# Sparse attention and sticky expert routing: units by batch, three batches routed on their own, twelve shared early tiles

**Profiler page.** One profiled execution on the slowest core, in us unless ns is written; L12 is line 12 of the kernel. 1 busy time (PEld: TensorE's weight loads), 2 busy tenths in 40 slices (PEclk: granted clock), 3 DMA queues, 4 the chain that ended last, 5 costly groups with the idle time before them and its releaser, 6 DMA issues.

```text
span 993.9 us, 16220 instructions
## 1 busy us (share of the span) xinstructions
PE 790.1 (79%) x3938; PEld 454.3 (46%) x3939; DVE 761.8 (77%) x1620; ACT 510.2 (51%) x1057; POOL 334.0 (34%) x561
## 2 busy tenths in 40 slices
PE   3766667676577686658889889888878999999996
PEld 1444344444354454435555555555454444444442
DVE  7999999999999999999999999999954101111110
ACT  3576566576666666447777667777740111111111
POOL 1244344244334334334544444544422111111101
PEclk7677776767857666677999999999999999999999
DMA  3180101000010104010245146154235154545500
GB/s 124 69 356 0 51 1 50 15 36 17 33 49 0 49 0 145 1 50 21 86 168 226 57 185 238 46 228 187 92 113 212 42 203 191 203 188 191 209 23 28
DMA packets 17642, 103.98 MB, mean 105 GB/s; under 512 B 2654, under 2 KB 5214, under 8 KB 13472
## 3 DMA queue, kind: packets, MB, share of 16 engines
q1 hardware_dynamic: 11424, 58.33, 15.7%
q10 hardware_dynamic: 2304, 33.56, 8.6%
q0 software_dynamic: 3840, 11.28, 3.3%
HBM read 93.72 MB, written 10.75 MB: 105 GB/s over the span
## 4 chain that ended last, share of the span: by engine, by line
DVE 40%; PE 29%; issue 24%; DMA 3%; ACT 2%; DVEq 2%; POOL 0%; ACTq 0%; POOLq 0%; SPq 0%
DVE top L1006 21%; DVE work L1014 14%; PE ps L701 10%; PE ps L706 10%; DMA w_sb<-in_w 2%; PE ps L541 1%; PE ps L533 1%; DVEq L202 1%; PE ps L422 1%; PE ps L690 1%; PE ps L412 1%; PE ps L451 1%; DVE rinv L977 1%; DVE top L1029 1%; DVE work L1033 1%
## 5 line engine op out<-in xcount | busy, mean ns | idle before, releaser
L1006 DVE MAX8 top<-work 128x8 f32<-128x576 f32 x423 | 304.6, 836 | 0.2 <-DVE gates L1104 0.2
L422 PE MATMUL ps<-id_sb,p_sb 128*128 128x128 f32 x720 | 137.3, 335 | 167.7 <-ACT p_sb L790 167.7
L1014 DVE MATCH_REPLACE8 work<-top,work 128x576 f32<-128x576 f32 x282 | 215.0, 834 | 0.0
L1349 POOL TENSOR_TENSOR p_sb<-s_sb,p_sb 128x576 f32<-128x576 f32 x143 | 203.2, 1421 | 33.5 <-ACT p_sb L783 25.0
L422 PEld LDWEIGHTS ps<-id_sb,p_sb 128*128 128x128 f32 x720 | 103.7, 175 | 207.6 <-issue 207.6
L783 ACT ACTIVATE p_sb<-s_sb,edge 128x576 f32<-128x576 f32 x143 | 110.3, 773 | 117.7 <-POOL edge L1344 117.7
L1241 DVE TENSOR_SCALAR moe<-ps 128x512 f32<-128x512 f32 x30 | 20.8, 692 | 191.0 <-PE ps L701 191.0
L1344 POOL TENSOR_SCALAR edge<-top 128x1 f32<-128x1 f32 x143 | 31.4, 219 | 367.2 <-DVE top L1006 354.3
L412 PE MATMUL ps<-qk_sb 64*128 64x288 f32 (+1 forms) x640 | 135.9, 560 | 7.1 <-DMA qk_sb<-in_qk 4.1
L798 ACT ACTIVATE pT_sb<-ps 128x640 f32<-128x640 f32 x144 | 101.3, 703 | 76.8 <-PE ps L422 76.7
L451 PE MATMUL ps<-pT_sb,v_sb 128*64 128x64 f32 (+5 forms) x1152 | 121.2, 373 | 8.9 <-ACT pT_sb L798 8.9
(11 more groups left out here) (162 smaller groups left out, 784.1 us busy)
## 6 DMA issues: line engine op xcount, KB each, us to landing
w_sb<-in_w SPq DMA_DIRECT2D x16, 2048.0 KB, 10.3
w_sb<-in_w ACTq DMA_DIRECT2D x16, 2048.0 KB, 11.0
qk_sb<-in_qk SPq DMA_DIRECT2D x15, 864.0 KB, 4.5
v_sb<-in_v SPq DMA_DIRECT2D x16, 320.0 KB, 2.8
x_dram<-x_sb SPq DMA_DIRECT2D x2, 1024.0 KB, 4.9
x_dram<-x_sb SPq DMA_DIRECT2D x2, 768.0 KB, 4.6
qk_sb<-in_qk SPq DMA_DIRECT2D x2, 432.0 KB, 3.5
x_dram<-x_sb SPq DMA_DIRECT2D x2, 256.0 KB, 2.4
```

Of the source, the lines that this page charges most:

```text
L422: mm = pe.transpose(ps[:, bank + c // 4, (c % 4) * P:(c % 4 + 1) * P], p_at(n % GROUP)[:, c * P:(c + 1) * P], id_sb[:, :])
L1006: dve.max(top[:, par, j, rnd, :], src).then_inc(chain, 1)
L1014: dve.match_replace(work[:, j, :], top[:, par, j, rnd, :], src, NEG).then_inc(chain, 1)
L1349: pool.tensor_tensor(p_at(j)[:, 0:S], s_at((GROUP * k + j) % RING), p_at(j)[:, 0:S], ALU.subtract).then_inc(added, 1)
```

**Timings so far.**

| | us |
|---|---|
| runs | 995.67, 997.14, 999.27 (median 997.14) |
| the profiled execution | 995.75, span 993.9 |
| TensorE busy | 790.1 (79%) |
| VectorE busy | 761.8 (77%) |
| ScalarE busy | 510.2 (51%) |
| GpSimd busy | 334.0 (34%) |
| moved | 103.98 MB, 105 GB/s over the span |

**Reference program.**

```python
scores = scale * np.matmul(q, k.transpose(0, 1, 3, 2))
kth = np.partition(scores, -top_k, axis=-1)[..., -top_k:-top_k + 1]
scores = np.where(scores >= kth, scores, -1000000000.0)      # then softmax, @ v
for b in range(B):
    prev_e = -1
    for s in range(S):
        fresh_e = int(np.argmax(logits[b, s]))
        if s == 0 or local_gate[b, s] < 0.5:
            e = fresh_e
        else:
            e = prev_e if prev_e >= 0 else fresh_e
        prev_e = e
        h = np.maximum(x[b, s] @ w1[e], 0.0)
        out[b, s] = p[e] * (h @ w2[e])
```

**Change tried.**

- A unit is now two heads of one batch (PAIRS = H // 2), so a batch is complete after every second round. In the ninth tile of a unit the two heads' last 64 rows stand above each other; `turn_back` uses two matmuls for it, and logits are kept per unit tile and summed over the heads when a batch is routed. All rounds are written out; there is no hardware loop in attention.
- Batches 0, 1 and 2 are routed on their own in rounds 2, 4 and 6. There are 20 columns (four batches of five blocks) where there were 18. The code of a batch is one row of 576; ScalarE turns it into resets, one scan (add, then min) carries the expert, `ids` turns the row back to columns, and ranks are products with a triangle and with ones in place of the second scan.
- An early tile holds the first 64 tokens of two experts: 12 tiles, four for each batch, 11 of them inside attention. Each product of such a tile is two matmuls with 64 result rows each, one per expert. It needs both experts' weights, so both buffers are reloaded for every tile: w1 of both after chunk 1, w2 of both after chunk 3.
- The planner spreads a batch's four tiles from group 4 of its routing round to group 1 of the next one.
- The last batch is routed alone after attention, and ranks of what is left of the first three are added. The table of tiles is made on VectorE.
- x shares one tensor with the weights: in the last stage the even experts stand where x stood. Expert 0 is loaded by SyncE when x has been written out, expert 1 by ScalarE in the course of the last early tile.
- x is written to DRAM by batch, with three transfers in place of two.

```diff
-PAIRS = B // 2
-UNITS = PAIRS * H
+PAIRS = H // 2
+UNITS = B * PAIRS
+BLOCKS = FULL + 1
+COLS = B * BLOCKS
+LANE = P // 2
+ROUNDS_E = B - 1
+TER = E // 2
+EARLY = ROUNDS_E * TER
+NT = (TOKENS - ROUNDS_E * LANE + E * (P - 1)) // P
+SURE = (TOKENS - ROUNDS_E * E * LANE) // P
...
         def early_parts():
-            at = [(q, j) for q in range(FROM, STEPS - 1) for j in range(SLOTS)][1:]
-            parts = [("turn", 0)] + [(c, t) for t in range(LAST) for c in range(CHUNKS)]
             table = {}
-            for n, part in enumerate(parts):
-                table.setdefault(at[n * len(at) // len(parts)], []).append(part)
+            for b in range(ROUNDS_E):
+                start, last = 2 * GROUPS * b + FROM, b == ROUNDS_E - 1
+                stop = (STEPS - 1, 0) if last else (2 * GROUPS * (b + 1) + 1, 1)
+                at = [(q, j) for q in range(start, STEPS) for j in range(SLOTS) if (q, j) < stop]
+                parts = [("turn", TER * b)] + [(c, t) for t in range(TER * b, TER * (b + 1) - last) for c in range(CHUNKS)]
+                for n, part in enumerate(parts):
+                    table.setdefault(at[n * len(at) // len(parts)], []).append(part)
...
+            sp.wait_ge(x_out, 16 * 3 * (B + 1))
+            load_w1(sp, 0, XAT, w_first)
+            load_w2(sp, 0, XAT + DC * F, w_first)
...
+            def ids(bank, at):
+                for j in range(BLOCKS):
+                    n = LEFT if j == FULL else P
+                    mm = pe.matmul(ps[0:n, bank, at + j:at + j + 1], placed[0:1, j * P:j * P + n], id_sb[0:1, 0:1],
+                                   start=True, stop=True)
...
             def early_first(t, half, bank=6, chunks=range(DC)):
-                at = t % 2 * DC * F + half * 512
                 for c in chunks:
-                    mm = pe.matmul(ps[:, bank, :], xT_sb[:, t % 2, c, :], w1_sb[:, at + c * F:at + c * F + 512],
-                                   start=c == 0, stop=c == DC - 1)
+                    for s in range(2):
+                        o, at = slice(LANE * s, LANE * s + LANE), w1_at(s, c) + half * 512
+                        mm = pe.matmul(ps[o, bank, :], xT_sb[:, t % 2, c, o], w_sb[:, at:at + 512],
+                                       start=c == 0, stop=c == DC - 1)
...
             def early_part(c, t):
+                    for s in range(2):
+                        load_w1(act, 2 * ((t + 1) % TER) + s, w1_at(s), ew1_in)
...
+                    if t < LAST:
+                        for s in range(2):
+                            load_w2(act, 2 * ((t + 1) % TER) + s, w2_at(s), ew2_in)
+                    else:
+                        load_w2(act, 1, DC * F, w_in)
...
+            seen = COLS - BLOCKS
+            pe.wait_ge(left_ready, 1)
+            ranks(ps[:, 1, 0:seen * E], slice(0, seen))
             early_first(LAST, 1, 4, range(0, 3))
+            pe.wait_ge(code_ready, B)
+            code_row(2)
...
+            def early_routes(b, k, rnd):
+                c = slice(b * BLOCKS, (b + 1) * BLOCKS)
                 if (k, rnd) == (2, 0):
+                    dve.wait_ge(lg_added, BIAS + 2 * GROUPS * (b + 1))
+                    choose(b)
                 elif (k, rnd) == (2, ROUNDS - 1):
+                    dve.wait_ge(reset_ready, b + 1)
+                    dve.tensor_tensor_scan(placed[:, :], reset[:, :], code_of(6), 0.0, ALU.add,
+                                           ALU.min).then_inc(placed_ready, 1)
+                elif (k, rnd) == (3, 0):
+                    owners(b, 6, 0)
+                    weigh(b)
+                elif (k, rnd) == (3, 1):
+                    dve.wait_ge(ranks_ps, b + 1)
...
-            with dve.Fori(1, ROUND0) as r:
+            for r in range(1, UNITS // 2):
                 largest(r, False)
```

More of the change, by code:

```diff
@@ new lines, in ranks @@
+            def ranks(out, cols, more=False):
+                every = ones[:, 0:1].to_broadcast([P, P])
+                n = cols.stop - cols.start
+                mm = pe.matmul(out, tri[:, :], own[:, cols, :], start=True, stop=n == 1)
+                out = out.rearrange("p (c e) -> p c e", e=E)
+                if more:
+                    mm = pe.matmul(out, every, left[:, :].unsqueeze(1).to_broadcast([P, n, E]), start=False, stop=False)
+                for c in range(n - 1):
+                    mm = pe.matmul(out[:, c + 1:n, :], every,
+                                   own[:, cols.start + c, :].unsqueeze(1).to_broadcast([P, n - 1 - c, E]),
+                                   start=False, stop=c == n - 2)
+                return mm
@@ L491, in early_routes @@
-                    pe.wait_ge(early_placed, 1)
-                    place = ps[:, 6, 0:TPU * GW].rearrange("p (c e) -> p c e", e=GW)
-                    halves = place[:, 0:2 * FULL, :].rearrange("p (t j) e -> p t j e", t=2)
-                    for c in range(FULL):
-                        pe.matmul(halves[:, :, c, :], row[:, c * P:(c + 1) * P], pick[0:2 * 32, 0, :, :],
-                                  start=True, stop=True)
-                    for two in range(2):
-                        mm = pe.matmul(place[LEFT * two:LEFT * two + LEFT, 2 * FULL, :], row[:, FULL * P:S],
-                                       pick[0:2 * 32, 0, two, :], start=True, stop=True)
@@ L605, in _ @@
             pe.wait_ge(consts_in, 64)
[L606 to L610 removed]
+            for r in range(UNITS // 2):
+                step(r, r == 0, r == UNITS // 2 - 1)
             r, k = UNITS // 2 - 1, GROUPS - 1
@@ L663, in _ @@
+            every = ones[:, 0:1].to_broadcast([P, P])
+            pe.matmul(ps[:, 5, 264:264 + E], every, left[:, :], start=True, stop=False)
+            for c in range(seen, COLS):
+                mm = pe.matmul(ps[:, 5, 264:264 + E], every, own[:, c, :], start=False, stop=c == COLS - 1)
+            mm.then_inc(totals_ps, 1)
+            ranks(ps[:, 1, seen * E:COLS * E], slice(seen, COLS), True).then_inc(ranks_ps, 1)
+            early_turn_h(LAST, 1)
             early_second(LAST, range(1, 4))
@@ L1160, in _ @@
-            largest(UNITS // 2 - 1, False)
             last_group()
             dve.wait_ge(lg_added, BIAS + UNITS // 2 * GROUPS)
-            late = slice(TPU, COLS)
-            choose(late, True)
-            high = slice(2 * 32, P)
-            placed, carried = s_sb[high, 0:S], s_sb[high, S:2 * S]
-            fresh_row = ps[high, 2:4, :].rearrange("p b n -> p (b n)")[:, 0:S]
-            dve.wait_ge(code_ps, 1)
-            dve.wait_ge(carry_done, 1)
-            step(dve.tensor_tensor_scan(placed, carried, fresh_row, 0.0, ALU.mult, ALU.add))
@@ L1188, in _ @@
-            step(dve.tensor_copy(table[0:1, 32:32 + E], ps[0:1, 5, 24:24 + E]))
-            dve.wait_ge(place_ps, 1)
-            place = ps[:, 1, 0:COLS * (E + 1)].rearrange("p (c e) -> p c e", e=E + 1)
+            choose(B - 1)
+            dve.wait_ge(reset_ready, B)
+            dve.tensor_tensor_scan(placed[:, :], reset[:, :], code_of(2), 0.0, ALU.add,
+                                   ALU.min).then_inc(placed_ready, 1)
+            owners(B - 1, 5, 256)
+            weigh(B - 1)
+            dve.wait_ge(totals_ps, 1)
```

621 lines of the change are left out of this document (276 added, 345 removed).

**Estimate beforehand.** VectorE's search bounds attention, TensorE the experts. From 995.75 us: tiles -60.2, expert weights +1, routing +7.5, its waits +2, loops -4.7, TensorE's lag +11, attention to experts +2, end +0.5 give 954.8 us, range 936 to 984.

**Outcome.** The kernel now needs 5.3% less time.

The changed kernel takes 943.33 us (median of four runs, 940.52 to 945.65) against 996.67 of the kernel before: a ratio of 0.9466, 95% interval 0.9452 to 0.9481, 53 us less. The forecast was 954.8 us, range 936 to 984. The profiled run of the changed kernel took 942.38 us, its span is 940.3, 53.6 less than before.

What follows compares the result with a forecast made beforehand.

Steps and rivals of the forecast that it cites:

- The bound and the saving: VectorE's search bounds attention, TensorE the experts; expert tiles fall from 15 to 11 at 15.05 us each, -60.2 us.
- the loops: VectorE in attention: writing all rounds out removes three idle gaps at loop ends, -4.7 us.
- routing with its waits: VectorE in attention: three routings in place of one, +7.5 us, and waits for TensorE's products, +2 us.
- waits for the row numbers: VectorE in attention waits for TensorE's products right after a routing round, 0.7 us each time, +2 us (0 to 6).
- TensorE's lag: Attention: TensorE needs 15.3 to 15.6 us a group against VectorE's 14.5 in early windows, +11 us (0 to 27).
- records without a partner: Early tiles' bursts: pairs run side by side, but unpaired first and last records add 0.43 us a burst.
- 6.6 + 2.5 - 6.3: Attention, each of two batches: group lag plus lag from the rising clock, less VectorE's lead, gives 2.8 us of waiting.
- the 2.5 us for the rising clock: Start of each batch's early work in attention: TensorE lags 2.5 us more while its clock rises.
- Weights in attention: Early tiles need 8 MB each, every 32 us; the loads stay hidden, 0 us.
- The lead is enough: Rival for attention: TensorE's lag never reaches VectorE and routing costs its lower bound, 939 us; chance 17%.
- The two halves do not overlap: Rival for early tiles: paired products run one after the other, 13.8 us more a tile, 1080 us; chance 4%.
- The queue binds: Rival for weight loads in attention: at some 200 GB/s an 8 MB tile takes 42 us against 32, 1060 us; chance 4%.

Runs made afterwards that it cites:

- e1: Kernel before with the attention rounds written out in place of hardware loops, nothing else changed: 990.03 us, ratio 0.9935 to the kernel before.
- e0: The changed kernel run again without any edit, as yardstick, with a second profile: 942.73 us, ratio 0.9467 to the kernel before.
- e11: Changed kernel with one more pair of 256-column products in every burst of the eleven early tiles in attention: 960.68 us, ratio 0.9644 to the kernel before.
- e6: Changed kernel without reloads of the early tiles' weights, all using those of experts 0 and 1: 945.06 us, ratio 0.9491 to the kernel before.
- e7: Changed kernel with the loads of the next tile's w1 issued after chunk 2 in place of chunk 1: 945.72 us, ratio 0.9494 to the kernel before.
- e3: Changed kernel with both products of a pair full width in the eleven early tiles, so they can't run side by side: 1084.84 us, ratio 1.0883.
- e2: Changed kernel with one full-width matmul, using the first expert's weights, for each pair of early-tile products: 944.97 us, ratio 0.9497 to the kernel before.
- e4: Changed kernel with the last pair of products of each early burst in attention repeated once: 979.73 us, ratio 0.9835 to the kernel before.
- e5: Changed kernel with the last pair of products of each early burst in attention repeated twice: 1055.06 us, ratio 1.0592 to the kernel before.

**Why the prediction was right or wrong.**

**The bound and the saving: right.** 11 tiles at 15.05 us, as counted from the routing. Of the three small waits for weights in the expert stage none came: -1.2 us in place of +1.

**VectorE: right in size.** Its last group begins 3.3 us later, forecast 4.8. e1 gives the loops 4.9 us (forecast 4.7), which leaves 8.2 for routing with its waits (forecast 9.5). Of the waits for the row numbers, put at 2 us, the trace shows none. What stands in their place is that routing operations get long beside GpSimd's subtraction, 1.15 + 1.9 us in this profile (the kernel before has one such, L1082 with 1.32 us at 392.96). The prediction had no term for this, so that the sizes are alike is luck.

**TensorE's lag: right in its rate, wrong in what VectorE feels of it.** The term was 11 us, 3.0 were measured, 8 of the 11.5 us between forecast and result. The rate came out: "falls behind by 0.8 to 1.1 us a group", a need of 15.3 to 15.6, against 0.9 and 15.4. But that was in part luck: the burst was put 0.3 us too long (0.43 in place of 0.14, half a microsecond a group), for I had explained the 0.24 us that line 451's burst takes over the ideal by records without a partner; and TensorE's busy share at full packing was put at 97% where the windows have 94%, which is as much the other way.

The step that failed is "6.6 + 2.5 - 6.3": the lag of a batch less the lead, in which VectorE was to wait 2.8, 2.8 and 3.9 us. It never waits. First, the lead was read from one group, the one at 651.43, and 6.3 us is the smallest between 576 and 706 us, where the leads of the kernel before run from 6.3 to 8.3; in the changed kernel the lag starts from 7.9. Second, the 2.5 us for the rising clock do not come on top. The clock does rise (0.59 from 246 to 262 us, 0.98 from 262 to 277), but at groups 15 and 16 VectorE is held up by its own routing and the lead is near 12 us, so that stretch costs nothing that counts; at group 18 the lead is whole. The lag from there is 4.6 and 5.9 us in the first two windows of this profile and 7.2 in both of e0, under 7.9 each time, and 4.3 in the third. At the end of attention 3.0 us are left of it, forecast 1.5. The margin is thin: e11, with 0.43 us more a burst, takes 960.7 us.

**Weights in attention: right, and shown.** e6 and e7: hidden, and still in time when issued 7 us later. The gathers behind the last loads land a little later: the first is issued at 756.48 and its rows are turned at 761.17, 4.7 us, where before it was 3.7. That is the 0.7 us between logits and experts; 2 were forecast.

**The rivals.** "The lead is enough", 939, is the one whose mechanism happened: the lag never reaches VectorE before the last group. It is 4 us low because it gave routing its lower bound. What was held against it, that a need above 14.5 does not fit in 14.5, is true and does not decide: the lead only has to last to the end of the window. So the forecast lies near the result, but of its TensorE term the rate was right and the consequence was not. "The two halves do not overlap" was priced at 1080; e3 built it, 1084.8. "The queue binds" is out by e6.

The Trainium skill (TensorEngine Tiling (Array Packing), Tiling Modes, Key Properties) has the TensorE drained at a change of tiling mode. The bursts stand mostly between full-width transposes, and e2's full-width bursts, which change no mode there, are shorter by 0.14 us from start to next start and leave the lead 0.3 us a group longer, 0.17 a burst. So drains and ends without a partner cost at most 0.17 us a burst together, where I had 0.43 for the ends alone and weighed 0.24 more for the drain; the 6 us of the sum that went with it don't show.

**What to carry to other kernels.**

When one engine is full and a second stands at 90% and is given more, don't divide busy time by the period: its own waits don't shrink. Follow the lead instead, group by group, from when the input is ready to when the full engine takes it: its slope is what the second engine lacks, and no average shows it. A window may be overfull as long as the lead lasts; here 0.9 us a group over some nine groups used up to 7.2 of 7.9 us and cost nothing before the end, and 0.8 us a group more cost 17.6 us. Count the tiles that a packing rule leaves, from the data, before anything else: four tiles of 15 us were worth more than every other term. And two experts with 64 tokens each cost TensorE only 0.14 us a burst of 3.44 us more than one with 128 if their products are written in alternating halves of the result rows; the price is double the weights, so check that the queue has the room.

**What the runs showed of the hardware.**

Alternating products with 64 result rows and 512 columns in float32 run in pairs with little overhead: 16 records take 3.58 us from their start to the next work's, 8 full-width ones 3.44. How repeats on one half stand matters: in e4 and e5 they stand directly behind each other, and while the first repeated pair adds 0.91 us, the second adds 1.72 (6.28 - 4.56), as if its halves ran one after the other; why, was not tried. A two-input VectorE operation of 0.20 us took 1.09 to 1.35 us when it began beside GpSimd's 1.4 us subtraction, and ended when that did. The queue ran at 305 GB/s over 60 us (share 0.77) beside a full VectorE, and VectorE lost nothing by it.
